# New orders of small work in units 0 to 3 of a fused retention and two-MoE kernel, one token sum moved from GpSimd to VectorE, and a place of its own for the fourth block of up weights

**Profiler page.** How to read it: one execution, slowest core, us unless ns; L and a number is a source line. 1 busy time by engine, 2 the same in 40 slices (tenths; PEclk the granted TensorE clock), 3 DMA queues, 4 the chain that set the end, 5 groups by cost and what they waited for, 6 DMA issues and landing times.

```text
span 841.0 us, 13007 instructions
## 1 busy us (share of the span) xinstructions
PE 824.5 (98%) x4786; PEld 761.2 (91%) x4786; DVE 549.2 (65%) x878; ACT 251.2 (30%) x483; POOL 467.7 (56%) x506
## 2 busy tenths in 40 slices
PE   8998999999999999999999999999999999999998
PEld 8878889999999999789989889899898898898997
DVE  4798978888888868764545545545545545545545
ACT  3586223333333334322222222212212222222221
POOL 3899987968787849932736326326325425425100
PEclk9999999999999999999999999999999999999999
DMA  9801020001010010101100110110110110110003
GB/s 351 315 33 51 1 72 29 26 28 50 26 51 26 26 51 26 51 2 50 52 20 30 51 35 16 51 45 7 50 51 1 51 51 1 51 51 1 25 13 139
DMA packets 12877, 43.17 MB, mean 51 GB/s; under 512 B 1424, under 2 KB 1808, under 8 KB 12816
## 3 DMA queue, kind: packets, MB, share of 16 engines
q1 hardware_dynamic: 12528, 41.69, 14.0%
q10 hardware_dynamic: 288, 0.65, 0.2%
HBM read 39.19 MB, written 3.15 MB: 50 GB/s over the span
## 4 chain that ended last, share of the span: by engine, by line
PE 82%; POOL 9%; DVE 4%; DMA 2%; issue 2%; SPq 1%; ACT 0%; DVEq 0%; POOLq 0%
PE bank L620 27%; PE bank L618 27%; PE bank L619 27%; POOL x_lo L290 3%; POOL w_lo L399 2%; DMA ring<-qkv 2%; POOL w_raw L370 2%; POOL x_sum L286 1%; POOL wd_lo L440 1%; DVE x_sum L286 1%; POOL w_hi L392 1%; POOL h_lo L459 0%; DMA w_raw<-wu 0%; PE bank L547 0%; DVE x_lo L290 0%
## 5 line engine op out<-in xcount | busy, mean ns | idle before, releaser
L618 PE MATMUL bank<-x_hi,w_hi 128*128 128x384 f32 x784 | 264.2, 337 | 7.3 <-POOL w_lo L399 2.9
L620 PE MATMUL bank<-x_lo,w_hi 128*128 128x384 f32 x784 | 262.9, 335 | 0.0
L619 PE MATMUL bank<-x_hi,w_lo 128*128 128x384 f32 x784 | 262.8, 335 | 0.0
L1212 DVE SCALAR_TENSOR_TENSOR out_acc<-bank,p_norm,out_acc 128x512 f32<-128x512 f32 (+1 forms) x181 | 135.1, 747 | 127.2 <-PE bank L620 126.9
L618 PEld LDWEIGHTS bank<-x_hi,w_hi 128*128 128x128 f32 x784 | 147.2, 188 | 15.6 <-issue 6.7
L399 POOL TENSOR_TENSOR w_lo<-w_raw,w_hi 128x256 fp32r<-128x256 f32 x196 | 151.2, 806 | 3.0 <-ACT w_hi L761 0.8
L619 PEld LDWEIGHTS bank<-x_hi,w_lo 128*128 128x128 f32 x784 | 147.2, 188 | 5.5
L620 PE MATMUL bank<-wd_lo,h_hi 128*128 128x512 f32 (+1 forms) x386 | 152.0, 394 | 0.0
L619 PE MATMUL bank<-wd_hi,h_lo 128*128 128x512 f32 (+1 forms) x386 | 151.6, 393 | 0.0
L618 PE MATMUL bank<-wd_hi,h_hi 128*128 128x512 f32 (+1 forms) x386 | 150.0, 389 | 1.4 <-DVE out_acc L1208 1.2
L620 PEld LDWEIGHTS bank<-x_lo,w_hi 128*128 128x128 f32 x784 | 147.1, 188 | 0.0
(11 more groups left out here) (86 smaller groups left out, 994.2 us busy)
## 6 DMA issues: line engine op xcount, KB each, us to landing
w_raw<-wu SPq DMA_DIRECT2D x28, 512.0 KB, 4.4
ring<-qkv SPq DMA_DIRECT2D x23, 512.0 KB, 9.1
wd_raw<-wd SPq DMA_DIRECT2D x22, 512.0 KB, 3.6
out<-out_acc SPq DMA_DIRECT2D x11, 256.0 KB, 2.0
ring<-qkv ACTq DMA_DIRECT2D x1, 512.0 KB, 7.4
y_first<-t_y_decay SPq DMA_DIRECT2D x1, 256.0 KB, 8.0
out<-out_acc SPq DMA_DIRECT2D x2, 128.0 KB, 1.8
small_sb<-small ACTq DMA_DIRECT2D x1, 126.0 KB, 5.2
```

Of the source, the lines that this page charges most:

```text
L618: pe.matmul(dst, s_hi, m_hi, start=first, stop=False, skip_group_check=True)
L619: pe.matmul(dst, s_lo, m_hi, start=False, stop=False, skip_group_check=True)
L620: return pe.matmul(dst, s_hi, m_lo, start=False, stop=last, skip_group_check=True)
L1212: nc.vector.scalar_tensor_tensor(out=to, in0=new, scalar=p, in1=to, op0=ALU.mult, op1=ALU.add).then_inc(posted, 1)
```

**Starting point.**

- median of 3 runs: 842.86 us (842.85 to 845.74)
- the profiled execution: 842.8 us, span 841.0 us
- TensorE (PE) busy: 824.5 us, 98% of the span
- VectorE (DVE) busy: 549.2 us, 65%
- GpSimd (POOL) busy: 467.7 us, 56%
- ScalarE (ACT) busy: 251.2 us, 30%
- TensorE's granted clock: 9 (tenths, 9 is 90% or more) in all 40 slices
- chain that ended last: PE 82%, POOL 9%, DVE 4%, DMA 2%, issue 2%

**Reference program.**

```python
# retention: B=2, H=8, S=768, D=64
for t in range(S):
    state = gamma[None, :, None, None] * state + np.einsum('bhd,bhe->bhde', k[:, :, t], v[:, :, t])
    y[:, :, t] = scale * np.einsum('bhd,bhde->bhe', q[:, :, t], state)

# MoE 1: x (1536, 512), w_gate and w_val (512, 1536), w_out (1536, 512)
rms = np.sqrt(np.mean(x * x, axis=-1, keepdims=True) + 1e-06)
xn = x / rms * rms_g
g = xn @ w_gate
silu = g * (1.0 / (1.0 + np.exp(-g)))
val = xn @ w_val
x = silu * val @ w_out

# MoE 2: 4 experts, w1 (4, 512, 1024), w2 (4, 1024, 512)
for e in range(E):
    h = np.maximum(x @ w1[e], 0.0)
    out += p[:, e:e + 1] * (h @ w2[e])
```

**Change tried.** GpSimd does the lo part of S3 ahead of that of A22 in the first half, and no longer forms S4 of the second half; VectorE forms it, between its c11 and hidden blocks of unit 1. ScalarE rounds S2 ahead of S3, and copies M7 of unit 2 out ahead of rounding the first hidden block. VectorE splits S2 ahead of c11 of unit 1, and sums c22 of unit 2 ahead of the splits of down weights and of the hidden block. Raw up weights of block 3 go to a tile of their own, w3_raw, in a place that is free once the squares of the normalisation are summed; its load no longer waits for the split of block 2, and the load of block 4 waits for block 2's split and not for block 3's. In units 0 to 3 and in block 3 nothing else changes.

```diff
--- before.py
+++ after.py
@@ -147,6 +147,8 @@
         w_hi = [at(f"w_hi{i}", [P, 7, 2, P], F32R, W_HI + 7 * KB * i) for i in range(2)]
         w_lo = [at(f"w_lo{i}", [P, 7, 2, P], F32R, W_LO + 7 * KB * i) for i in range(2)]
         w_raw = at("w_raw", [P, 8, 2, P], F32, W_RAW)
+
+        w3_raw = at("w3_raw", [P, 4, 2, P], F32, LAST)
 
         wd_hi = [at(f"wd_hi{i}", [P, 7, 2 * P], F32R, WD + 15 * KB * i) for i in range(2)]
         wd_lo = [at(f"wd_lo{i}", [P, 7, 2 * P], F32R, WD + 15 * KB * i + 7 * KB) for i in range(2)]
@@ -299,8 +301,15 @@
                 sp.dma_start(ring[:, n % RING, 2:4, :], qkv[n][:, 2:4, :]).then_inc(values_in[n % RING], 16)
 
             def load_w(c):
+                if c == 3:
+                    sp.wait_ge(norm_done, 4)
+                    sp.wait_ge(w_in, 16 * c)
+                    sp.dma_start(w3_raw[:, :, :, :], wu[c]).then_inc(w_in, 16)
+                    return
                 if c >= 1:
-                    sp.wait_ge(w_ready, NP * c)
+                    sp.wait_ge(w_ready, NP * (c - 1 if c == 4 else c))
+                    if c == 4:
+                        sp.wait_ge(w_in, 16 * c)
                 sp.dma_start(w_raw[:, 4:8, :, :], wu[c]).then_inc(w_in, 16)
 
             def load_wd(d):
@@ -366,20 +375,27 @@
                 sq = squares[n // SPB % 2][:, n % SPB, :, :]
                 nc.gpsimd.tensor_tensor(sq[:, 0:2, :], sq[:, 0:2, :], sq[:, 2:4, :], ALU.add).then_inc(squares_added, 1)
 
-            def w_op(to, a, b):
-                return nc.gpsimd.tensor_tensor(w_raw[:, WS[to], :, :], w_raw[:, WS[a], :, :], w_raw[:, WS[b], :, :],
-                                               ALU.subtract).then_inc(w_sums, 1)
+            def w_block(c, name):
+
+                if c == 3 and name[0] == "B":
+                    return w3_raw[:, WS[name] - 4, :, :]
+                return w_raw[:, WS[name], :, :]
+
+            def w_op(c, to, a, b):
+                return nc.gpsimd.tensor_tensor(w_block(c, to), w_block(c, a), w_block(c, b), ALU.subtract).then_inc(w_sums, 1)
 
             def sum_w_13(c):
                 pool.wait_ge(w_in, 16 * (c + 1))
-                w_op("T1", "B12", "B11")
-                w_op("T3", "B22", "B12")
+                if c == 3:
+                    pool.wait_ge(w_ready, NP * c)
+                w_op(c, "T1", "B12", "B11")
+                w_op(c, "T3", "B22", "B12")
 
             def sum_w_24(c):
                 pool.wait_ge(w_sums, 4 * c + 1)
-                w_op("T2", "B22", "T1")
+                w_op(c, "T2", "B22", "T1")
                 pool.wait_ge(w_sums, 4 * c + 3)
-                w_op("T4", "B21", "T2")
+                w_op(c, "T4", "B21", "T2")
 
             def sum_w(c):
                 sum_w_13(c)
@@ -389,14 +405,19 @@
                 pool.wait_ge(w_sums, 4 * c + 4)
                 if c >= 2:
                     pool.wait_ge(up_done, up_count(last_unit(c - 2), "M3"))
-                nc.gpsimd.tensor_scalar(w_hi[c % 2][:, :, :, :], w_raw[:, 0:7, :, :], 1.0, 1.0,
-                                        ALU.mult, ALU.mult).then_inc(w_hi_ready, 1)
+                if c == 3:
+                    nc.gpsimd.tensor_scalar(w_hi[c % 2][:, 0:4, :, :], w_raw[:, 0:4, :, :], 1.0, 1.0, ALU.mult, ALU.mult)
+                    nc.gpsimd.tensor_scalar(w_hi[c % 2][:, 4:7, :, :], w3_raw[:, 0:3, :, :], 1.0, 1.0,
+                                            ALU.mult, ALU.mult).then_inc(w_hi_ready, 1)
+                else:
+                    nc.gpsimd.tensor_scalar(w_hi[c % 2][:, :, :, :], w_raw[:, 0:7, :, :], 1.0, 1.0,
+                                            ALU.mult, ALU.mult).then_inc(w_hi_ready, 1)
 
             def split_w_lo(c, first=0, last=NP):
 
                 pool.wait_ge(w_hi_ready, c + 1)
                 for _, _, _, ws, _ in PRODUCTS[first:last]:
-                    nc.gpsimd.tensor_tensor(w_lo[c % 2][:, WS[ws], :, :], w_raw[:, WS[ws], :, :],
+                    nc.gpsimd.tensor_tensor(w_lo[c % 2][:, WS[ws], :, :], w_block(c, ws),
                                             w_hi[c % 2][:, WS[ws], :, :].bitcast(F32),
                                             ALU.subtract).then_inc(w_ready, 1)
 
@@ -468,11 +489,6 @@
                 pool.wait_ge(x_normal, 8 * k + 8)
                 token_sum(nc.gpsimd, k, "S3", slice(0, 1))
                 token_sum(nc.gpsimd, k, "S3", slice(1, 2)).then_inc(sum_ready["S3"], 1)
-
-            def sum_4(k):
-                pool.wait_ge(x_ready["S2"], k + 1)
-                token_sum(nc.gpsimd, k, "S4", slice(0, 1))
-                token_sum(nc.gpsimd, k, "S4", slice(1, 2)).then_inc(sum_ready["S4"], 1)
 
             pool.wait_ge(small_in, 16)
             scale_v(0)
@@ -500,15 +516,14 @@
                     sum_3(0)
                 elif n == 10:
                     split_w_lo(1, 0, 3)
+            part_lo(0, "S3")
             part_lo(0, "A22")
-            part_lo(0, "S3")
             split_w_lo(1, 3, NP)
             part_lo(1, "A11")
             part_lo(1, "A12")
             sum_3(1)
             part_lo(1, "A22")
             part_lo(1, "S3")
-            sum_4(1)
             part_lo(1, "S4")
             split_wd_lo(0, 1)
             hidden_lo(0, 2)
@@ -938,15 +953,15 @@
             copy_up(1, "M6", u2)
             copy_up(1, "M7", u3)
             part_hi(1, "S1")
+            part_hi(1, "S2")
             part_hi(1, "S3")
-            part_hi(1, "S2")
             copy_up(2, "M1", m1)
             silu(1, 0)
             silu(1, 1)
             copy_up(2, "M6", u2)
             part_hi(1, "S4")
+            copy_up(2, "M7", u3)
             hidden_hi(0, 0)
-            copy_up(2, "M7", u3)
             hidden_hi(0, 1)
             copy_up(3, "M1", m1)
             silu(2, 0)
@@ -1306,20 +1321,21 @@
             sum_of(1, "S2")
             c22_sum(1)
             part_lo(1, "S1")
+            part_lo(1, "S2")
             c11(1)
-            part_lo(1, "S2")
+            sum_of(1, "S4")
             hidden(1, 1)
             c12(1)
             hidden(1, 0)
             hidden_sum(0, "S3")
+            c22_sum(2)
             split_wd_lo(0)
+            hidden_lo(0, 0)
+            hidden_sum(0, "S2")
             c11(2)
-            hidden_sum(0, "S2")
-            c22_sum(2)
-            hidden_lo(0, 0)
             hidden_sum(0, "S4")
+            hidden_lo(0, 1)
             hidden_sum(0, "S1")
-            hidden_lo(0, 1)
             post1(0, 0, 2)
             hidden(2, 1)
             c12(2)
```

**Forecast.** The prediction took TensorE to bound the kernel, with only idle times to remove. 1.1 us up to the second pair of down tiles plus 2.0 us at block 3 made 3.1 us, giving 839.8 us, range 837.6 to 841.6.

**After the run.** About level: a run takes 0.49% less time than it did.

| | before | after |
|---|---|---|
| median | 843.72 us (842.57 to 845.74, 6 runs) | 839.90 us (839.29 to 840.57, 6 runs) |
| profiled execution, span | 842.8 us, 841.0 us | 839.62 us, 837.8 us |
| TensorE busy | 824.5 us | 824.4 us |
| idle times of TensorE between 58 and 120 us | 7.2 us | 3.8 us |

The ratio is 0.9951, with a 95% interval of 0.9938 to 0.9965. The 3.8 us between the medians (3.0 against the median known at the prediction) are idle time and clock: TensorE's busy time is the same, and so, nearly, are its idle times behind 120 us: 3.4 us before and 3.2 us after. The last row of the table adds up the idle times of the list of waits.

A forecast was written before the change was run, and what follows sets the result against it.

The forecast's parts named there:

- Block 3 gives its 2.0 us in full: Weight block 3: GpSimd loses its 3.58 us load wait and comes about 3 us earlier, so TensorE's 2.0 us wait goes.
- GpSimd's split of S3 ends at 78.45 us and does not move, so M7 of unit 2 gains 0.3 us: Unit 2: M6 is freed, but M7 needs GpSimd's lo part of S3, leaving about 0.3 of the 1.35 us.
- The 1.51 us before M4 go, and TensorE is 1.8 us ahead there: Unit 2: with the S4 sum on VectorE and M7's copy ahead, M4's 1.51 us wait goes; TensorE about 1.8 us ahead.
- The second pair of down tiles comes near 87.2 us, a gain of 1.1 us: Down tiles: VectorE's list, with its down-weight split behind the c22 sum, holds TensorE; 87.2 instead of 88.30 us.
- The lists give 1.1 us, all told: Up to the second pair of down tiles, the engines' new orders and moved S4 sum gain 1.1 us in all.
- The sum of 3.1 us: Whole kernel: 1.1 us up to the second down-tile pair plus 2.0 us at block 3, kept to the end.
- The other side: Down tiles: S4 sum and later c11 of unit 1 delay VectorE, losing about 3 us more than block 3 gives; 844 us.

The follow-up runs named there:

- The lists alone: The kernel before with all new orders of the engines' work and the S4 sum on VectorE, block 3 loaded as before: 843.19 us, ratio 0.9993.

**Why the prediction was right in its sum and wrong in one of its two parts.**

The measured time is 839.9 us, where 839.8 was forecast, in the range of 837.6 to 841.6. The main cause of the gain is the raw weights of block 3. Before, GpSimd stood 3.58 us waiting for their load, and TensorE 2.02 us before unit 5. With the place of its own alone the kernel took 840.48 us, where the kernel before took 844.39 on the same chip; with all else but that it took 843.19 us, which cannot be told from the kernel before.

Two traces are compared here from a moment ahead of the change, at 57.80 us in the kernel before and at 57.49 in the changed one; the 0.3 us between them are no gain of the change.

- *Block 3 gives its 2.0 us in full.* Right. The wait is gone (M1 of unit 5 at 110.89 us instead of 113.82), and with block 3's own tile alone unit 5 starts 2.09 us sooner from that moment. One reason given for it was too large: GpSimd was to come to block 3 about 3 us earlier besides the 3.58 us, and it ended block 2 at 103.21 us instead of 104.05, 0.84 us earlier. That was still enough. There is more to the wait, which the forecast did not have: in half of the executions of the kernel before the clock fell behind it. With the wait filled by ten matmuls nobody needs, the kernel before took 842.17 us, and no execution reached 844 us any more. So the wait cost 2.0 us always and about 2.5 us more in every second execution. This is why the medians differ by 3.8 us, more than the forecast's 3.1. Against the half of the executions of the kernel before without that fall (842.46 us) the gain is 2.6 us.
- *GpSimd's split of S3 ends at 78.45 us and does not move, so M7 of unit 2 gains 0.3 us.* This step failed. The split ended later, and M7 started at 79.29 instead of 78.91 us, 0.7 us later from the common moment. VectorE's splits and its new sum lie beside GpSimd's work, whose sum of S3 took 3.42 us instead of 2.71 and whose split of A22 took 3.40 instead of 2.70. With the S4 sum alone put back on GpSimd the split of A22 took 2.68 us and M7 started at 78.16 us, 0.3 us sooner than before from the common moment, just as the forecast had it. So the moved sum is what broke this step. The end of that split was no fixed number in the kernel before either: a second execution had it at 78.89 us, since there it was GpSimd and not VectorE that paid for their overlap.
- *The 1.51 us before M4 go, and TensorE is 1.8 us ahead there.* The wait did go: with the S4 sum alone moved, 0.19 us were left of it. But TensorE was not ahead. It had just waited 2.05 us for M7 and then ran 3.4 us at half clock, and the first pair of down tiles started at 85.10 us against 85.09. Two waits of 1.35 and 1.51 us had become waits of 0.71 and 2.05 us, and the clock took the rest.
- *The second pair of down tiles comes near 87.2 us, a gain of 1.1 us.* It came at 88.14 us, a gain of 0.16, which is less than the 0.3 us that the start of that execution happened to give. That VectorE's list holds this pair was right: wherever the pair had to wait, it starts 0.7 us behind the start of VectorE's copy of the first down tile (0.68 to 0.70 in ten traces), and with a full clock ahead of it (ten matmuls in the wait before M7) it still waited 1.85 us. With VectorE's split of down weights put ahead of the c22 sum again, its first copies ahead of the S1 sum, and one swap each on GpSimd and ScalarE, the pair came at 85.31 us.
- *The lists give 1.1 us, all told.* Too much. The lists alone brought unit 5 forward by 0.68 us, in one trace of a kernel whose traces can differ by 0.46 us there. In it are two waits that the forecast had not counted (0.51 us before M7 of unit 0 and 0.58 us before a later down tile) and GpSimd's earlier arrival at block 3, where the wait fell from 2.02 to 1.45 us without the new tile. The moved sum alone brings 0.99 us. The other swaps give nothing: with block 3's tile and all swaps but the moved sum the kernel took 840.50 us, with the tile alone 840.48. One swap that was not in the change, GpSimd's S3 ahead of A22 in the second half, removes the wait before M7 and takes 1.0 us more off the kernel.
- *The sum of 3.1 us.* By the trace unit 5 came 2.62 us sooner, 0.5 us less than the forecast, for the lists were overpriced. Between the medians lie 3.8 us, 0.7 us more than the forecast, since the clock, which was not in the sum, gives back more than it takes. Block 3 was priced well. That the time itself was hit to 0.1 us is luck: 842.86 us, the median of three from which the sum was taken off, was 0.9 us under the later median of six, and the sum was 0.7 us too small.
- *The other side* (VectorE pushed back so far that the kernel loses 3 us more at the down tiles than block 3 gives) did not come: the second pair was at 88.14 us, where it was at 88.30 before.

**What to carry to other kernels.**

Where several engines feed TensorE from lists in strict order, freeing one product is worth only as much as the next one allows, so follow the chain two or three products on, engine by engine, before adding up waits. A sum moved from GpSimd to VectorE is not free for GpSimd: price it with what it does to GpSimd's rows beside it. A buffer of its own that took a load off the path was the sure part of this change. A wait of TensorE near 2 us can be dearer than its length, since the clock may fall behind it; here it did in half of the executions.

**What the runs showed of the hardware.**

- The granted clock fell from 2.4 to 1.2 GHz, for about 3.4 us, in a TensorE stream that was about 98% busy as a whole. It fell behind single waits of 1.72, 1.84, 2.02 and 2.05 us; before each of them TensorE had waited once already a little earlier (0.83, 2.06, 0.57 and 0.71 us). It did not fall behind every one: the same 2.05 us wait was followed by a clock of one half (0.50) in one execution and of 1.00 in another, and a wait of 1.97 us by no fall. It fell in none of the five executions with block 3's tile alone; the longest wait in units 0 to 5 of the profiled one is 1.49 us. The Trainium skill, page TensorE: Matmul & The Clock Gate, Part 1, has the same two levels, set by how busy the engine has been.
- The price of a fall depends on what follows. Behind block 3 it cost 2.5 us (844.95 against 842.46 us), more than the 1.5 to 1.6 us that the slowed matmuls themselves lose (one every 0.32 us instead of 0.173, for 3.4 us). The one trace that has it shows the rest: a new wait of 0.67 us before a down tile, about 6 us behind the end of the slow stretch. Behind M7 of unit 2, where VectorE holds TensorE next, the second pair of down tiles came 0.45 us later with the fall than without.
- The same GpSimd split of 128x384 took 1.00 us at the least and up to 1.82 us beside two-input work of VectorE. When such a split and one of VectorE of 128x768 started together, in two executions of the same kernel, one time VectorE's took 1.82 us and GpSimd's 1.01, the other time 0.96 and 1.82.
